# Reordered prologue of a fused gated-attention and expert kernel: loads, squares, routing columns, first slot's vector work

## The diff under test

Four orders change and the amount of filling; no arithmetic of the result does.

- SyncE: the gates of slot 1 are loaded behind the last part of the weights, not ahead of the routing columns and of eight of the twelve parts.
- ScalarE: the squares and inverses of slot 0's preparation come ahead of all copies of `turned_out`; the copies follow, partly between the squares of slot 1.
- TensorE: of the twelve `out_logits` four come ahead of the first scores, four behind pair 0's and four behind pair 1's, where 20 filling matmuls stood. 44 filling matmuls stand ahead of the first four and 16 behind pair 2, where there were 36 among the twelve and 20 behind pair 2. Four PSUM banks hold turned blocks, not five.
- VectorE, first slot only: parts of slot 1's preparation are moved behind attention's steps.

```diff
-        WT, WR = 5, KT
+        WT, WR = 4, KT
...
             load_keys(0, 0)
             load_queries(0, 0)
-            load_gates(1, 1)
-            load_real(1, 1)
             sp.dma_start(wr[:], w9.rearrange("(k p) f -> p k f", p=P)).then_inc(s["ld_w"], 16)
             for n in range(len(stages), 12):
                 load_part(n)
+            load_gates(1, 1)
+            load_real(1, 1)
...
+            def out_part(i):
+
+                for f in range(4 * i, 4 * i + 4):
+                    out_logits(f)
+                    if f + WT < NF1:
+                        turn_out(f + WT)
+
+            def idle(n):
+
+                for i in range(n):
+                    pe.matmul(ps[:, DOWN + CU - 1, 0:TG], wah[:, i % KC, 0:P], wah[:, i % KC, 0:TG], start=True, stop=True)
...
-                        if j == 0 and pr < GRP:
-                            warm((10, 10, 20)[pr])
+                        if static and u == 0 and j == 0 and pr < GRP:
+                            if pr < GRP - 1:
+                                out_part(pr + 1)
+                            else:
+                                idle(16)
...
             for f in range(WT):
                 turn_out(f)
-            for f in range(NF1):
-                out_logits(f)
-                if f + WT < NF1:
-                    turn_out(f + WT)
-                warm(3)
+            idle(44)
+            out_part(0)
             slots_of(slot, NU)(pe)
...
             weights_of(0, 8)
-            turned_out(0, 3)
-            squares2(0, 0, 0)
-            turned_out(3, 6)
-            squares2(0, 0, 1)
-            turned_out(6, 8)
-            squares2(0, 0, 2)
+            for i in range(GRP):
+                squares2(0, 0, i)
             for i in range(GRP):
                 inverse2(0, 0, i)
-            turned_out(8, NF1)
+            turned_out(0, 4)
             for i in range(GRP):
+                turned_out(4 * (i + 1), min(4 * (i + 2), NF1))
                 squares(1, 1, i)
...
                 masked(0)
-                prep("newton", 2)
-                prep("scale", 0)
-                added(0)
-                state(0)
-                low_part(0)
...
+                if first:
+                    prep("newton", 2)
+                    added(0)
+                    state(0)
+                    prep("scale", 0)
+                    low_part(0)
+                    prep("scale", 1)
+                    masked(1)
+                    prep("scale", 2)
+                    added(1)
+                    state(1)
+                    prep("scaled")
+                    low_part(1)
+                    prep("first_gates")
+                    masked(2)
+                    prep("pair_products")
+                    added(2)
+                    prep("pair_sums")
+                    low_part(2)
+                    prep("next_pairs", 1)
+                    prep("next_pairs", 2)
+                else:
...
```

More of the change, by code:

```diff
@@ L319, in _, with turn_out, out_logits @@
         def _(pe):
+            def turn_out(f):
+                n = 8 + f // KC
+                if f % KC == 0:
+                    pe.wait_ge(s["ld_part"][n % len(stages)], 16 * (n // len(stages) + 1))
+                if f == 0:
+                    pe.wait_ge(s["w_split"], 8)
+                if f >= WT:
+                    pe.wait_ge(s["wt_copied"], f - WT + 1)
+                for c in range(KC):
+                    mm = pe.transpose(ps[:, f % WT, c * P:(c + 1) * P], stages[n % len(stages)][:, f % KC, c * P:(c + 1) * P], ident)
+                mm.then_inc(s["wt_turned"], 1)
+            def out_logits(f):
+                pe.wait_ge(s["wt_copied"], f + 1)
+                for c in range(KC):
+                    mm = pe.matmul(ps[:, WR, f * (E + 1):(f + 1) * (E + 1)], wt[f % len(wt)][:, c * P:(c + 1) * P], wr[:, c],
+                                   start=(c == 0), stop=(c == KC - 1))
+                mm.then_inc(s["wr_made"], 1)
+            def out_part(i):
[6 more added lines that the diff above has]
+                    pe.matmul(ps[:, DOWN + CU - 1, 0:TG], wah[:, i % KC, 0:P], wah[:, i % KC, 0:TG], start=True, stop=True)
             def slot(b, par):
@@ L372, in warm @@
                     if static and u == 0:
-                        for i in range(n):
-                            pe.matmul(ps[:, DOWN + i % CU, 0:TG], wah[:, i % KC, 0:P], wah[:, i % KC, 0:TG], start=True, stop=True)
+                        idle(n)
                 def scores(j):
@@ L521, in rest_of_weights @@
                 mm.then_inc(s["w_turned"], 1)
[L523 to L547, removed]
             pe.wait_ge(s["ld_const"], 16)
@@ L1142, in state @@
                     dve.wait_ge(s["z_ready"], 2 * (2 * CU - 1) * b + 2 * (CU * par + j + 1))
+                first = static and u == 0
                 masked(0)
-                prep("newton", 2)
-                prep("scale", 0)
-                added(0)
-                state(0)
-                low_part(0)
[L1150 to L1164, removed]
+                if first:
[20 more added lines that the diff above has]
+                else:
+                    prep("newton", 2)
+                    prep("scale", 0)
+                    added(0)
+                    state(0)
+                    low_part(0)
+                    prep("scale", 1)
+                    masked(1)
+                    prep("scale", 2)
+                    prep("scaled")
+                    added(1)
+                    state(1)
+                    prep("first_gates")
+                    prep("pair_products")
+                    low_part(1)
+                    masked(2)
+                    prep("pair_sums")
+                    added(2)
+                    prep("next_pairs", 1)
+                    prep("next_pairs", 2)
+                    low_part(2)
                 prep("next_pairs", 3)
```

## What the kernel has to compute

```python
# attention: q, k, v, a_re, a_im are (4, 8, 768, 48)
mag = sqrt(a_re * a_re + a_im * a_im)
scale = minimum(mag, 0.999) / (mag + 1e-06)
a_re_n, a_im_n = a_re * scale, a_im * scale
for t in range(S):
    new_re = ar * S_re - ai * S_im        # ar, ai: the gates of step t, per row of S
    new_im = ar * S_im + ai * S_re
    S_re, S_im = new_re + outer(k[t], v[t]), new_im
    y[t] = q[t] @ S_re
# feed-forward on the 3072 rows of 384
x = ((y @ w_a) * (y @ w_b)) @ w_out
# experts
do_compute = x @ w_skip > 0
e_idx = argmax(x @ w_gate); gate_w = softmax(x @ w_gate)[e_idx]
out = x + gate_w * (relu(x @ w1[e_idx]) @ w2[e_idx])   # where do_compute, else x
```

## Baseline

| what | value |
|---|---|
| median of three runs | 971.42 us |
| the profiled execution | 975.43 us, span 973.6 us |
| PE busy over the span | 906.8 us (93%) |
| DVE busy | 677.3 us (70%) |
| ACT busy | 377.9 us (39%) |
| PE busy from 20 to 30 us | 9.00 us |
| PE busy from 30 to 35 us | 3.24 us |
| PE busy from 35 to 40 us | 4.71 us, granted clock 0.66 |
| PE busy from 97 to 104 us | 4.76 us, granted clock 0.74 |
| from 104 to 107 us | 3.00 us, granted clock 0.50 |
| PE busy from 120 to 200 us | 76.22 us of 80 |

### One profiled run, no edit

One profiled execution on the slowest core, in us unless ns is written; L12 is line 12 of the kernel. 1 busy time (PEld: TensorE's weight loads), 2 busy tenths in 40 slices (PEclk: granted clock), 3 DMA queues, 4 the chain that ended last, 5 costly groups with the idle time before them and its releaser, 6 DMA issues. The chain is left out here.

```text
span 973.6 us, 15991 instructions
## 1 busy us (share of the span) xinstructions
PE 906.8 (93%) x5758; PEld 792.7 (81%) x5758; DVE 677.3 (70%) x1421; ACT 377.9 (39%) x841; POOL 144.9 (15%) x142
## 2 busy tenths in 40 slices
PE   1899899999999999999999999999999993999997
PEld 0598878887887888878878878887888873999997
DVE  5978797788679877967887787879322104875771
ACT  5663145226413532442254144324222223554550
POOL 1000011012101200210111021012101462001001
PEclk9999899999999999999999999999999995999999
DMA  9826522072034205210620352011125414666540
GB/s 239 212 70 191 115 57 51 17 171 66 24 74 116 66 18 134 82 49 18 171 60 24 73 132 58 17 49 50 41 81 185 172 65 151 222 225 226 182 156 26
DMA packets 58901, 100.60 MB, mean 103 GB/s; under 512 B 8934, under 2 KB 50552, under 8 KB 58816
## 3 DMA queue, kind: packets, MB, share of 16 engines
q1 hardware_dynamic: 42576, 76.29, 28.5%
q10 hardware_dynamic: 13680, 18.68, 6.6%
q0 software_dynamic: 2560, 4.51, 1.2%
HBM read 82.32 MB, written 15.77 MB: 101 GB/s over the span
## 5 line engine op out<-in xcount | busy, mean ns | idle before, releaser
L359 PE MATMUL ps<-s_wo,s_gsb 128*128 128x393 f32 x576 | 205.0, 494 | 0.0
L1221 POOL TENSOR_TENSOR s_gsb<-s_asb,s_bsb 128x384 f32<-128x384 f32 x96 | 102.7, 1070 | 675.8 <-ACT s_bsb L639 675.8
L359 PEld LDWEIGHTS ps<-s_wo,s_gsb 128*128 128x128 f32 x576 | 106.5, 190 | 56.0 <-POOL s_gsb L1221 0.3
L343 PE MATMUL ps<-s_xh,s_wah 128*128 128x384 f32 x288 | 85.2, 404 | 1.4 <-ACT s_asb L639 0.9
L639 ACT COPY s_asb<-ps 128x384 f32<-128x384 f32 x96 | 45.7, 476 | 96.1 <-PE ps L343 94.8
L343 PE MATMUL ps<-s_xh,s_wbh 128*128 128x384 f32 x288 | 69.9, 351 | 6.0 <-ACT s_bsb L639 5.7
L1099 DVE TENSOR_TENSOR s_att<-ps,con 128x512 f32<-128x512 f32 x48 | 30.9, 687 | 59.7 <-PE ps L390 59.7
L639 ACT COPY s_bsb<-ps 128x384 f32<-128x384 f32 x96 | 45.5, 474 | 57.4 <-PE ps L343 57.4
L343 PE MATMUL ps<-s_xh,s_wbl 128*128 128x384 f32 x288 | 66.3, 339 | 0.0
L343 PE MATMUL ps<-s_xl,s_wbh 128*128 128x384 f32 x288 | 66.2, 338 | 0.0
L343 PEld LDWEIGHTS ps<-s_xh,s_wah 128*128 128x128 f32 x288 | 50.4, 189 | 19.0 <-ACT s_asb L639 2.9
(11 more groups left out here) (241 smaller groups left out, 1951.0 us busy)
## 6 DMA issues: line engine op xcount, KB each, us to landing
s_wo<-in_w_out ACTq DMA_DIRECT2D x95, 192.0 KB, 2.4
s_tp<-in_w SPq DMA_DIRECT2D x8, 1536.0 KB, 6.3
s_gim<-in_w SPq DMA_DIRECT2D x8, 1536.0 KB, 7.3
s_vt<-in_v_t SPq DMA_DIRECT2D x8, 576.0 KB, 6.4
out_rows<-s_x SPq DMA_DIRECT2D x21, 192.0 KB, 3.8
s_gim<-in_aim_t SPq DMA_DIRECT2D x16, 216.0 KB, 3.3
s_gre<-in_are_t SPq DMA_DIRECT2D x16, 216.0 KB, 4.4
s_qk<-in_k_t SPq DMA_DIRECT2D x16, 216.0 KB, 4.0
```

The costliest lines, as they stand in the source:

```text
L343: mm = pe.matmul(ps[:, bank, 0:TG], w_[:, c, f * P:(f + 1) * P], x_[:, of, c], start=(i == 0), stop=(i == len(products) - 1))
L359: mm = pe.matmul(ps[:, DOWN + t, 0:ROW_OUT], gsb[:, n % 2, t * P:(t + 1) * P], wo[:, f % WO_BUFS], start=(f == 0), stop=(f == NF1 - 1))
L1221: pool.tensor_tensor(gsb[:, x % 2], asb[:, x % 2], bsb[:, x % 2], ALU.mult).then_inc(s["g_ready"], 1)
```

## On the chip

Change in run time: +1.6%.

The change makes the kernel slower: 986.63 us median of four runs (984.96 to 988.84) against 970.83 us (969.88 to 972.33) for the kernel before, run alongside, a ratio of 1.0163 with a 95% interval of 1.0137 to 1.0189. That is 15.8 us more, where 4 us less were forecast. The profiled execution took 987.38 us, its span is 985.5 us. The profile of before is of an execution of 975.43 us, slower than all of these four, so that the two traces lie 11.9 us apart and not 15.8.

A forecast was written before the change was run, and what follows sets the result against it. PE is nearly always busy from about 115 us, so the first feed-forward matmul's start counts: about 3.5 us reaching the second chunk plus 0.7 us for the last low part, summed as 4 to 6 us; 967.0 us, range 963.5 to 970.8.

The forecast's parts named there:

- slot 1's preparation had 4.5 us of slack: Before slot 1's scores: 4.5 us estimated slack for the last pair, so 4.6 us more VectorE preparation costs perhaps 1 us.
- in the first slot the moves mostly trade places: VectorE, first slot: low_part(0) stands behind scale(0) and state(0) anyway, so about 3.5 of 4.5 us reach the second chunk.
- 16 filling matmuls less as 3 us won: PE's chain up to the first scores: 16 filling matmuls fewer net, about 0.19 us each, 3.0 us gained.
- the fourth pair's scores, the last of the first chunk, 4.5 us earlier: End of prologue: less filling, earlier w_b and earlier VectorE preparation together start these scores about 4.5 us earlier.
- this way to a slower kernel: PE idles between 44 filling matmuls and late copies, clock halves, slot 1 waits: about 975 us; slower given 0.08.
- 2.6 us of VectorE's waits for squares and inverses: VectorE's last preparation of slot 0: waits of 1.92, 0.5 and 0.4 us behind copies go, ending some 2.6 us earlier.
- up to 2.15 us of a late load: Prologue: with slot 1's gates later, w_b's first part lands in time, removing up to 2.15 us of ScalarE's wait.
- the third chunk's wait for VectorE would stay near 2 us: Third chunk, first slot: its 2.24 us wait for VectorE stays near 2 us; the clock dip perhaps shrinks.

## Afterwards

### Why the prediction was wrong

The forecast was 4 us faster, and the kernel is 15.8 us slower (986.63 against 970.83 us). The main cause is two of its reorderings together, 15.6 us: VectorE's new order, and ScalarE's copies behind all squares and inverses. With VectorE's order put back in the changed kernel it took 978.38 us, and with the copies moved ahead again on top of that 971.07 us, the time of the kernel before (ratio 0.9983, 0.9964 to 1.0003). The two steps are 8.3 and 7.3 us by the medians and 5.5 and 11.1 us in the traces, so that both are large is shown, and which is larger is not.

- **The first cause is VectorE's new order in the first slot.** The same order alone in the kernel before cost 8 us (ratio 1.0082). The forecast said that slot 1's preparation had 4.5 us of slack up to slot 1's scores, so that 4.6 us more work ahead of it would cost about 1 us. That step failed: it took the wrong deadline. Slot 1's preparation is needed from 32 us before the scores on (126.6 against 158.7 us before the change), by ScalarE's squares in the second feed-forward block, and a copy that PE needs stands behind those squares. PE waited there for 2.38 us already before the change, so the slack was less than nothing, and it waited 7.18 us after it. The squares are only the first such place: with them one block later the changed kernel still took 985.91 us, with 5.5 us of waits, now spread to copies behind ScalarE's later operations on the same preparation. The forecast also said that in the first slot the moves mostly trade places. They don't: VectorE stood idle at attention's steps with preparation still to do, 8.7 us against 3.2 us from the first mask to the norms (the step behind the spreads), and PE got a new wait of 1.7 us at the second chunk's scores.
- **The second cause is that ScalarE's copies come behind all squares and inverses.** The forecast counted 16 filling matmuls less as 3 us won, and put the fourth pair's scores, the last of the first chunk, 4.5 us earlier. That step failed too: it took the length of PE's work, and neither its start nor its clock. The routing columns began at 50.1 us before and at 56.6 us after, since their copies now wait for the spreads and six inverse operations. PE idled 3.25 us there, its clock fell from full to half for over 20 us, and the fourth scores came 7.4 us later. The clock has a large part in it: with 20 more filling matmuls in the gap and the routing columns as late as ever the changed kernel took 979.70 us, 6.9 us less. The forecast had named this way to a slower kernel, with 975 us, and held it for unlikely.
- **The gains were those of one execution.** The forecast counted 2.6 us of VectorE's waits for squares and inverses (of 1.92, 0.5 and 0.4) and up to 2.15 us of a late load, all read from the one profile. In a second profile of the same kernel the first two of these waits were gone, the load's was 1.01 us, and slot 0's factors ended at 65.6 us instead of 67.7; in the changed kernel they ended at 65.4. With the squares ahead of two copies, or the gates loaded last, in the kernel before the time did not move (ratios 1.0004 and 0.9997).
- **Right was** that the load order splits the weights sooner (the transposes that follow start at 44.18 us, against 48.43 and 46.38 us in two profiles of the kernel before), and that the third chunk's wait for VectorE would stay near 2 us: 2.09 us after, 2.24 before. The wait could be had by another move: with the second chunk's low part alone moved ahead of the first gates and the pair products, in all slots, the kernel before took 962.81 us.

Three things are open. VectorE's order costs 8 us in the medians and 5 to 6 us in the traces. Why the clock falls in the unfilled routing work isn't settled: with 64 filling matmuls ahead and no idle time it fell within 65 to 70 us, with filling between the columns as well it fell at 74 us, and in both kernels other executions were 4 to 7 us faster at a higher mean clock. And from the scores of slot 1's third chunk to the end 14 traces of kernels that are the same there took 780.1 to 786.9 us, so that a total from one execution says little about 3 us in the first slot.

### What to carry to other kernels

For work that runs one slot ahead, look for the first instruction that waits for it on any engine, and for what stands behind that instruction; the consumer by name may be much later. Here a move on a busy engine paid where the moved work fell into that engine's own idle time: the move that did so gained 1.1%, the set of moves that opened new idle time lost 0.8%. Read a wait of 2 us in a prologue from two profiles before counting it as a gain, and when a median and its profiled execution differ, say which of the two a row explains.

### What the runs showed of the hardware

PE's clock fell to half in stretches in which the rows show PE without idle time, with nine-column matmuls, transposes and scores but no wide filling matmuls between them: at 64 filling matmuls ahead it was 1.00 from 45 to 65 us, 0.77 to 70 us and 0.50 to 75 us; with the first copies and columns ahead of 44 filling matmuls it was 0.93 from 60 to 65 us and 0.50 to 70 us.

The clock can differ between two executions of one kernel behind the same wait. Behind PE's wait of 2.38 us in the third feed-forward block the next three matmuls took 1.33 us in the first profile of the kernel before (clock 0.77 from 125 to 130 us) and 0.79 us in the second (1.00).

The same kernel's prologue differs by 2 us between two profiled executions: the first transposes of `w_out` started at 48.43 and at 46.38 us.
